# Attention one tile ahead: a tile's values and the next tile's scores in one block, and the last output step of the first MLP before pair 1

**Trace summary.** One profiled execution on the slowest core, in us unless ns is written; L12 is line 12 of the kernel. 1 busy time (PEld: TensorE's weight loads), 2 busy tenths in 40 slices (PEclk: granted clock), 3 DMA queues, 4 the chain that ended last, 5 costly groups with the idle time before them and its releaser, 6 DMA issues.

```text
span 843.5 us, 13425 instructions
## 1 busy us (share of the span) xinstructions
PE 824.6 (98%) x5400; PEld 771.6 (91%) x5400; DVE 534.1 (63%) x806; ACT 372.2 (44%) x586; POOL 149.9 (18%) x212
## 2 busy tenths in 40 slices
PE   4999999999999999999999899999999999999998
PEld 3999999999999999999999798888898898898896
DVE  6656555545455455544444688888877777877775
ACT  4544433434434444334333444554634534534434
POOL 4221245313314511410110012102000000000000
PEclk9999999999999999999999899999999999999999
DMA  7542244424525423431655234668622456622402
GB/s 259 166 158 68 89 150 165 149 87 164 176 87 175 153 98 114 151 126 66 228 181 188 88 138 151 218 257 324 248 88 93 170 200 246 239 88 104 159 0 76
DMA packets 35837, 128.27 MB, mean 152 GB/s; under 512 B 5184, under 2 KB 5184, under 8 KB 35776
## 3 DMA queue, kind: packets, MB, share of 16 engines
q1 hardware_dynamic: 23328, 79.44, 26.3%
q0 software_dynamic: 12448, 47.98, 16.1%
HBM read 91.49 MB, written 35.91 MB: 151 GB/s over the span
## 4 chain that ended last, share of the span: by engine, by line
PE 91%; DVE 5%; ACT 2%; DMA 1%; issue 1%; SPq 0%; DVEq 0%
PE psum L831 8%; PE psum L846 8%; PE psum L844 8%; PE psum L845 8%; PE psum L832 7%; PE psum L833 7%; PE psum L963 7%; PE psum L964 7%; PE psum L962 7%; PE psum L941 6%; PE psum L940 6%; PE psum L942 6%; PE psum L777 1%; PE psum L806 1%; PE psum L789 1%; DVE pool_words L680 1%
## 5 line engine op out<-in xcount | busy, mean ns | idle before, releaser
L605 DVE TENSOR_TENSOR pool_words<-psum,pool_words 128x384 f32<-128x384 f32 x96 | 53.5, 557 | 151.9 <-ACT pool_words L423 151.9
L846 PE MATMUL psum<-g_hi,w_lo 128*128 128x384 f32 x384 | 128.4, 334 | 0.0
L844 PE MATMUL psum<-g_hi,w_hi 128*128 128x384 f32 x384 | 128.3, 334 | 0.0
L845 PE MATMUL psum<-g_lo,w_hi 128*128 128x384 f32 x384 | 128.3, 334 | 0.0
L831 PE MATMUL psum<-x_hi,w_hi 128*128 128x384 f32 x360 | 125.1, 347 | 0.0
L832 PE MATMUL psum<-x_lo,w_hi 128*128 128x384 f32 x360 | 120.4, 334 | 0.0
L833 PE MATMUL psum<-x_hi,w_lo 128*128 128x384 f32 x360 | 120.3, 334 | 0.0
L423 ACT ACTIVATE pool_words<-psum 128x384 f32<-128x384 f32 x96 | 47.0, 489 | 134.6 <-PE psum L833 129.3
L940 PE MATMUL psum<-w_hi 128*128 128x384 f32 x288 | 97.2, 338 | 3.6 <-DVE pool_words L697 3.2
L941 PE MATMUL psum<-w_lo,w_hi 128*128 128x384 f32 x288 | 98.2, 341 | 0.0
L942 PE MATMUL psum<-w_hi,w_lo 128*128 128x384 f32 x288 | 97.8, 339 | 0.0
(11 more groups left out here) (101 smaller groups left out, 1544.1 us busy)
## 6 DMA issues: line engine op xcount, KB each, us to landing
w_hi<-s_hi SPq DMA_DIRECT2D x24, 896.0 KB, 4.6
w_lo<-s_lo SPq DMA_DIRECT2D x24, 896.0 KB, 6.5
pool_words<-w_out POOLq DMA_DIRECT2D x32, 256.0 KB, 3.7
w_hi<-t_hi SPq DMA_DIRECT2D x18, 384.0 KB, 4.9
w_lo<-t_lo SPq DMA_DIRECT2D x18, 384.0 KB, 5.6
pool_words<-w POOLq DMA_DIRECT2D x24, 256.0 KB, 3.8
pool_words<-qT SPq DMA_DIRECT2D x18, 256.0 KB, 2.8
pool_words<-kT SPq DMA_DIRECT2D x18, 256.0 KB, 3.7
```

What stands on the lines that cost most here:

```text
L844: pe.matmul(ps, w_hi[:, 1, cols], g_hi[:, s, :], start=f == 0, stop=False)
L845: pe.matmul(ps, w_hi[:, 1, cols], g_lo[:, s, :], start=False, stop=False)
L846: mm = pe.matmul(ps, w_lo[:, 1, cols], g_hi[:, s, :], start=False, stop=f == FT - 1)
```

**Timings so far.**

- median of 3 runs: 845.29 us (844.95 to 846.3)
- the profiled execution: 845.35 us
- its span in the profile: 843.5 us
- TensorE matmul busy: 824.6 us, 98%
- TensorE weight load busy: 771.6 us, 91%
- VectorE / ScalarE / POOL busy: 534.1 / 372.2 / 149.9 us
- mean granted TensorE clock: 0.996 of 2.4 GHz

**Task.**

```
scores = q_c @ k_c.T / 8;  attn = softmax(scores);  a = attn @ v_c      # chunks of 64
x = a as (2304, 512)
h = x @ w_in   (512 -> 2048);  y = (h - tanh(h)) @ w_out                # first MLP
h = y @ w2_in  (512 -> 2048);  out = (h * tanh(softplus(h))) @ w2_out   # second MLP
```

**Change tried.**

```diff
-SCORES_AT = {1 + 5 * i: i for i in range(GROUP_TILES)}
-TURN_AT = {3 + 5 * i: i for i in range(GROUP_TILES)}
-VALUES_AT = {4 + 5 * i: i for i in range(GROUP_TILES)}
+FIRST_SCORES_AT = 1
+TURN_AT = {3 + 4 * i: i for i in range(GROUP_TILES)}
+BLOCK_AT = {5 + 4 * i: i for i in range(GROUP_TILES)}
...
-SLOTS = (3, 4, 5, 6, 8, 9, 10, 11, 13, 14)
+SLOTS = (2, 3, 4, 5, 7, 8, 9, 11, 12, 13)
...
             def keep_x(t, i, splits):
+                if GROUP_TILES <= t < TILES - 1:
+                    act.wait_ge(scores_ready, t + 2)
                 act.wait_ge(values_ready, t + 1)
...
-                               attention_banks(t)[0].rearrange(...), ACT.Copy).then_inc(x_next_done, 1)
+                               attention_banks(t)[1].rearrange(...), ACT.Copy).then_inc(x_next_done, 1)
...
+                    if not last and f - 1 in BLOCK_AT:
+                        t = t0 + BLOCK_AT[f - 1]
+                        keep_x(t, BLOCK_AT[f - 1], g + 1)
+                        if t + 1 < TILES:
+                            exps(t + 1)
...
             copy_turned(2)
-            split_chunk_hi(2)
             keep_x(1, 1, 0)
             keep_x(2, 2, 0)
             split_x_hi(0)
+            split_chunk_hi(2)
...
-                if pair < ALL_PAIRS:
+                if 1 < pair < ALL_PAIRS or pair == 0:
                     keep_m1(pair)
-                if pair == 1:
-                    keep_y(GROUPS - 1)
...
                 if pair > 0:
                     unit_hi(2 * pair - 2)
                     inverse(2 * pair - 1)
+                if pair == 1:
+                    keep_y(GROUPS - 1)
+                    keep_m1(pair)
...
             def shift(t):
                 dve.wait_ge(scores_ready, t + 1)
+                if t > GROUP_TILES:
+                    dve.wait_ge(x_next_done, t)
...
             split_chunk_lo(1)
+            split_x_lo(0)
             split_chunk_lo(2)
-            split_x_lo(0)
...
                 if pair > 0:
                     unit_lo(2 * pair - 2)
-                if pair < ALL_PAIRS:
+                if 1 < pair < ALL_PAIRS or pair == 0:
                     take_u3(pair)
+                if pair == 1:
+                    keep_y(GROUPS - 1)
                 if pair > 0:
                     gate(2 * pair - 1)
+                if pair == 1:
+                    take_u2(pair)
+                    take_u3(pair)
...
             def values(t):
-                ps = attention_banks(t)[0]
+                ps = attention_banks(t)[1]
...
+                    if not last and f in BLOCK_AT:
+                        values(t0 + BLOCK_AT[f])
+                        if t0 + BLOCK_AT[f] + 1 < TILES:
+                            scores(t0 + BLOCK_AT[f] + 1)
...
             y1(GROUPS - 1, FT - 3)
             y1(GROUPS - 1, FT - 2)
-            for i in (M1, M6, M7, M4):
+            y1(GROUPS - 1, FT - 1)
+            for i in (M1, M6, M7, M4, M2, M5):
                 product(1, i)
-            y1(GROUPS - 1, FT - 1)
-            product(1, M2)
-            product(1, M5)
```

More of the change, by code:

```diff
@@ L460, in mlp1_group @@
                         keep_y(g - 1)
-                    if not last and f - 1 in SCORES_AT:
-                        exps(t0 + SCORES_AT[f - 1])
+                    if g == 0 and f - 1 == FIRST_SCORES_AT:
+                        exps(t0)
                     if not last and f - 1 in TURN_AT:
                         copy_turned(t0 + TURN_AT[f - 1])
-                    if not last and f - 1 in VALUES_AT:
-                        keep_x(t0 + VALUES_AT[f - 1], VALUES_AT[f - 1], g + 1)
+                    if not last and f - 1 in BLOCK_AT:
[3 more added lines that the diff above has]
+                            exps(t + 1)
                     if f == FT - 1 and not last:
@@ L632, in mlp1_group @@
                         keep_y(g - 1)
-                    if not last and f - 1 in SCORES_AT:
-                        shift(t0 + SCORES_AT[f - 1])
+                    scores_of = None
+                    if g == 0 and f - 1 == FIRST_SCORES_AT:
+                        scores_of = t0
+                    if not last and f - 1 in BLOCK_AT and t0 + BLOCK_AT[f - 1] + 1 < TILES:
+                        scores_of = t0 + BLOCK_AT[f - 1] + 1
+                    if scores_of is not None:
+                        shift(scores_of)
                     if f == FT - 1 and not last:
@@ L637, in mlp1_group @@
                     minus_tanh(n)
-                    if not last and f - 1 in SCORES_AT:
-                        normalise(t0 + SCORES_AT[f - 1])
+                    if scores_of is not None:
+                        normalise(scores_of)
                     if g == 0 and f < FT - 2:
@@ L854, in mlp1_group @@
                     hidden(g, f)
-                    if not last and f in SCORES_AT:
-                        wait_for_scores(t0 + SCORES_AT[f])
-                    if not last and f in VALUES_AT:
-                        wait_for_values(t0 + VALUES_AT[f])
+                    if g == 0 and f == FIRST_SCORES_AT:
+                        wait_for_scores(t0)
+                    if not last and f in BLOCK_AT:
+                        wait_for_values(t0 + BLOCK_AT[f])
+                        if t0 + BLOCK_AT[f] + 1 < TILES:
+                            wait_for_scores(t0 + BLOCK_AT[f] + 1)
                     if f >= lag:
@@ L862, in mlp1_group @@
                         y1(g - 1, FT + f - LAG1)
-                    if not last and f in SCORES_AT:
-                        scores(t0 + SCORES_AT[f])
+                    if g == 0 and f == FIRST_SCORES_AT:
+                        scores(t0)
                     if not last and f in TURN_AT:
                         turn(t0 + TURN_AT[f])
-                    if not last and f in VALUES_AT:
-                        values(t0 + VALUES_AT[f])
+                    if not last and f in BLOCK_AT:
+                        values(t0 + BLOCK_AT[f])
+                        if t0 + BLOCK_AT[f] + 1 < TILES:
+                            scores(t0 + BLOCK_AT[f] + 1)
                 if not last:
```

4 lines of the change are left out of this document (2 added, 2 removed).

**Forecast.** In the first MLP's groups TensorE is never idle, so only its own queue counts; at the seam it idles and then runs at half clock. 845.35 - 5.3 - 6.9 = 833.1, less 0.06 for the median: 833.0 us, range 831.8 to 836.5.

**Effect.** The edit saved 1.5% of the run time.

Four executions of the changed kernel gave a median of 833.21 us (831.74 to 834.11), beside 845.69 us for the kernel before on the same chip: the ratio of the two is 0.9851, with a 95% interval of 0.9833 to 0.9869. The profiled execution took 832.69 us with a span of 830.9 us. A second set of runs of the same kernel gave 834.43 us beside 844.68 (ratio 0.9877, 0.9864 to 0.9891). The change saves 12.5 us in the one set and 10.3 in the other; what part of that difference the start may have is told with the runs on the start.

A forecast was written before the change was run, and what follows sets the result against it.

The forecast's parts named there:

- Part 1, the joined blocks: Attention in the first MLP: 14 score blocks move behind 14 values blocks, each saving 0.38 us, 5.3 us in all.
- a joined block then costs 0.83 + 0.45 = 1.28: TensorE's attention blocks: one block's price plus a second half at 0.45 us, instead of 1.66 us for two apart.
- the two rows' 0.43 and 0.47: Two trace readings of a joined block's second half at full clock, in us; the forecast took the middle, 0.45.
- so the moves cost nothing: Moved attention blocks: new waits stay hidden by TensorE's own steps, with covers of 2.6 us, 1.3 in the first group.
- The rival that the blocks save nothing: Joined attention blocks: second half at pace 0.86, or TensorE drains between values and scores; 838.4 us, chance 0.13.
- Part 2, the seam: Seam to the second MLP: M2's stall becomes 0.1 us instead of 3.2, M3 starts at 469.5 instead of 476.39; gain 6.9 us.
- The schedule: Event times at the seam on the old clock: keep_y from 461.29, take_u3 from 464.65 to 465.2, M2 at 465.25.
- about 3.4 for the half clock: Seam: the 1.2 GHz stretch's share of the 6.98 us excess, beside 3.2 idle and short waits for the rest.
- The rival that the gain is given back in pairs 3 to 6: Second MLP: VectorE's longer loop makes TensorE wait at M3 of these pairs; time up to 840.0 us, chance 0.07.
- The slower rival: Attention tiles: a softmax chain above 8.3 us (5.7 counted) stops TensorE; at 9.5, 849.8 us; chance 0.04.
- Part 3, the start: Start: splits of x go ahead of the third weight chunk's; taken as 0, at most 0.1 us gained.

The follow-up runs named there:

- blocks_apart: Changed kernel with scores issued ahead of the output step and values behind it, so no longer adjacent: 837.94 us, 0.9913 of the kernel before.
- sums_later: Changed kernel with POOL's additions of the first group held back until the splits of x are done: 833.11 us, 0.9868 of the kernel before.
- scores_twice: Changed kernel with the scores of every joined block computed twice into the same place: 840.47 us, 0.9938 of the kernel before.
- blocks_only: Changed kernel with the seam's order on TensorE, ScalarE and VectorE as before: 841.52 us, 0.9952 of the kernel before.
- start_old: Changed kernel with the third weight chunk's splits ahead of those of x again: 833.84 us, 0.9869 of the kernel before.
- seam_filled: Kernel before with 30 unused 128-column matmuls in TensorE's seam wait, and take_c21 of pair 1 waiting for them: 842.63 us, 0.997 of the kernel before.
- seam_pe_old: Changed kernel with TensorE running M1, M6, M7 and M4 ahead of y1 step 15 as before: 840.05 us, 0.9947 of the kernel before.

**Why the prediction was right.**

**Time.** 833.21 us against 833.0 predicted, within the range of 831.8 to 836.5. Part of that closeness is luck: the profiled execution's start was 1.4 us shorter, which no step of mine contains, and that covers the 0.8 of attention and the 0.2 of the seam that I had too high. Against the second set, 834.43, the prediction is 1.4 too low, still within its range.

**Part 1, the joined blocks (5.3 predicted, 4.5 measured).** The step "a joined block then costs 0.83 + 0.45 = 1.28" measured 1.30, and the second half 0.465, inside the two rows' 0.43 and 0.47. 14 x 0.36 = 5.0, and `blocks_apart` shows 5.1. The mis-sized piece is the sentence "so the moves cost nothing": at the end of the first group VectorE's splits of x need a cover too, and I counted only the chunk's split behind the softmax. The rows of before showed 0.15 us of cover there, with two of POOL's additions in the splits; the new order of `SLOTS` and blocks puts a third one in, TensorE lost 0.5 us, and `sums_later` gave 0.6 back.

**The rival that the blocks save nothing** fell with `scores_twice`: a second half costs neither 0.86 nor 0.80.

**Part 2, the seam (6.9 predicted, 6.7 measured).** M2 0.19 us late instead of 0.1, with a slower first matmul behind it, M3 10.67 us behind the start of `y1` step 15 instead of 10.5, no low clock. The schedule was right to 0.1 us for most of its events: `keep_y` was to start at 461.29, 2.28 us after the step, and did (455.35 - 453.07); `take_u3` was to begin at 464.65, 5.64 us behind the step, and began 5.73 behind it. The term inside it, "about 3.4 for the half clock", was wrong: 1.9 in that profile, 2.6 in `blocks_only`. It did no harm, since the sum used the whole excess and not its parts; a change that had only kept the clock up would have been predicted 1.5 too good. The excess itself is not a fixed number: the same order at the seam had a stretch of 17.38 us in one profile and 18.07 in the other.

**The rival that the gain is given back in pairs 3 to 6** fell: 367.1 to 367.2 us from M3 of pair 1 to the end in every version, as the prediction's reading of the waits in the earlier trace rows had it. **The slower rival** fell: TensorE never waits for the softmax in the groups.

**Part 3, the start (0 predicted).** Right for the edit, by `start_old`. The stretch moved by 1.4 for another reason: the clock rose 5.3 us sooner in the one profile than in the other.

**What to carry to other kernels.**

Count the price of a block of small matmuls from the pace of the matmuls around it, not from its own row: 0.37 us of each block is for going in and out, and joining two blocks saves just that. Where TensorE's wait is followed by a low clock, half the length of the low stretch can be more than it costs, because TensorE would have waited again for the other engines; a filling of useless matmuls in the wait measures the clock's share alone. Cut the span at events that both kernels have before crediting a change: here the lone scores of tile 3 began between 24.99 and 27.60 us in kernels whose start was not filled, a spread of 2.6 us beside the 4.5 that the joined blocks are worth.

**What the runs showed of the hardware.**

- From the first hidden product to the scores of tile 3 are 4.5 us where the trace's record of the clock begins ahead of that product (19.4 to 20.6 us), and 5.65 to 6.59 where it begins 2.9 to 4.9 us behind it; until then 384 columns take 0.32 us, the 1.2 GHz pace. With work in TensorE's earlier waits the record begins at 4.4 and 5.3 us.
- 64x64 matmuls on four quarters of the array in turn run at 14.5 ns a row for 96 rows on end.
- Four VectorE subtractions with both inputs in SBUF went from 1.96 to 3.60 us beside POOL's additions, and these from 0.73 to 1.05 us each.
- In `seam_filled` 30 matmuls in a wait of 3.4 us kept the granted clock at 1.00; without them it fell to 0.50 for 6.8 us, which cost 1.9 us in one profile and 2.6 in another. Behind the wait of 4.2 us in `seam_pe_old` it fell for 3.4 us.
